# Attention ahead of two expert layers: pooled items of the next batch dealt out between tile items, fewer unread products, keys on a second queue

**Profiler page.** How to read it: one execution, slowest core, us unless ns; L and a number is a source line. 1 busy time by engine, 2 the same in 40 slices (tenths; PEclk the granted TensorE clock), 3 DMA queues, 4 the chain that set the end, 5 groups by cost and what they waited for, 6 DMA issues and landing times.

```text
span 946.7 us, 19340 instructions
## 1 busy us (share of the span) xinstructions
PE 883.0 (93%) x7228; PEld 785.6 (83%) x7228; DVE 646.4 (68%) x1818; ACT 329.5 (35%) x1041; POOL 144.0 (15%) x182
## 2 busy tenths in 40 slices
PE   7999999982299999999999999999999999999996
PEld 7688878771298889999899989898898998999995
DVE  4475858448778976877787766667777877775432
ACT  2666777733154143123214211331241142143111
POOL 4653736310100010010011001100100110020001
PEclk9589999775599999999999999999999999999998
DMA  7666471014453340212213020302122130231000
GB/s 161 150 145 173 103 173 49 19 52 134 136 166 114 100 141 2 89 55 90 90 35 113 1 90 26 111 13 90 52 90 85 37 112 1 90 109 37 1 1 34
DMA packets 122629, 77.29 MB, mean 82 GB/s; under 512 B 64232, under 2 KB 105192, under 8 KB 122536
## 3 DMA queue, kind: packets, MB, share of 16 engines
q1 hardware_dynamic: 119368, 65.83, 25.2%
q0 software_dynamic: 3168, 10.23, 3.4%
HBM read 66.59 MB, written 9.44 MB: 80 GB/s over the span
## 4 chain that ended last, share of the span: by engine, by line
PE 86%; DVE 7%; ACT 3%; issue 2%; DMA 1%; SPq 1%; POOL 0%; DVEq 0%; ACTq 0%; POOLq 0%
PE banks L936 22%; PE banks L937 20%; PE banks L938 20%; PE banks L954 3%; PE banks L258 3%; PE banks L307 2%; PE banks L359 2%; PE banks L270 2%; PE banks L330 2%; ACT prob L527 2%; PE banks L945 1%; PE banks L301 1%; PE banks L980 1%; PE banks L345 1%; PE banks L371 1%
## 5 line engine op out<-in xcount | busy, mean ns | idle before, releaser
L1446 ACT CAST hid<-act 128x256 fp32r<-128x256 f32 (+1 forms) x128 | 55.5, 434 | 326.5 <-DVE act L1275 326.5
L936 PE MATMUL banks<-xy,win 128*128 128x256 f32 (+1 forms) x480 | 143.9, 300 | 0.0
L938 PE MATMUL banks<-xy,win 128*128 128x256 f32 (+1 forms) x480 | 142.1, 296 | 0.0
L937 PE MATMUL banks<-xy,win 128*128 128x256 f32 (+1 forms) x480 | 142.0, 296 | 0.0
L1273 DVE TENSOR_SCALAR neg<-banks,alph 128x256 f32<-128x256 f32 (+1 forms) x128 | 66.1, 517 | 93.7 <-PE banks L938 81.5
L936 PE MATMUL banks<-wout,hid 128*128 128x512 f32 x288 | 116.2, 403 | 0.5 <-DVE hid L1281 0.5
L937 PE MATMUL banks<-wout,hid 128*128 128x512 f32 x288 | 113.4, 394 | 0.0
L938 PE MATMUL banks<-wout,hid 128*128 128x512 f32 x288 | 112.8, 392 | 0.0
L1481 POOL DMA_INDIRECT rows<-x_rows,id_new x24 | 23.2, 966 | 514.6 <-DVE id_new L1240 509.7
L936 PEld LDWEIGHTS banks<-xy,win 128*128 128x128 f32 x480 | 91.2, 190 | 4.9
L937 PEld LDWEIGHTS banks<-xy,win 128*128 128x128 f32 x480 | 91.2, 190 | 3.9
(11 more groups left out here) (202 smaller groups left out, 1892.9 us busy)
## 6 DMA issues: line engine op xcount, KB each, us to landing
raw<-in_moe_w SPq DMA_DIRECT2D x128, 256.0 KB, 3.3
qn<-in_q SPq DMA_DIRECT2D x48, 96.0 KB, 2.5
kn<-in_k SPq DMA_DIRECT2D x48, 96.0 KB, 2.5
vn<-in_v SPq DMA_DIRECT2D x4, 1152.0 KB
x_rows<-xs SPq DMA_DIRECT2D x24, 192.0 KB, 2.4
raw<-in_moe_w_in SPq DMA_DIRECT2D x16, 256.0 KB, 3.2
raw<-in_moe_w_out SPq DMA_DIRECT2D x16, 256.0 KB, 3.8
vw<-in_v SPq DMA_DIRECT2D x16, 204.0 KB
```

Of the source, the lines that this page charges most:

```text
L936: nc.tensor.matmul(out_ap, a_hi, b_hi, start=start, stop=False)
L937: nc.tensor.matmul(out_ap, a_lo, b_hi, start=False, stop=False)
L938: return nc.tensor.matmul(out_ap, a_hi, b_lo, start=False, stop=stop)
L1446: nc.scalar.copy(hid[:, (FC + j) % 3, 0, 0:CHUNK[k]], act[:, j % 2, 0:CHUNK[k]]).then_inc(h_hi, 1)
```

**Starting point.**

- time, median of 3 (lowest to highest): 953.35 us (952.63 to 963.37)
- span of the profiled execution: 946.7 us
- TensorE busy: 883.0 us (93%)
- VectorE, ScalarE, GpSimd busy: 646.4, 329.5, 144.0 us
- chain that ended last: TensorE 86%, VectorE 7%, ScalarE 3%

**Task.**

```python
q_d = q.reshape(B, H, Sd, 4, D).mean(axis=3)      # k_d, v_d the same; Sd = 144
out_up = np.repeat(sm_attn(q_d, k_d, v_d), 4, axis=2)
mask = np.abs(pos[:, None] - pos[None, :]) < 4
scores = np.where(mask, scale * q @ k.T, -1e9)    # full length, a band of 7
out_local = softmax(scores) @ v
attn_out = out_up + out_local                     # 2304 rows of 512
x = moe(attn_out)       # logits = x @ w_gate, greedy assignment with a capacity, relu(x @ w1) @ w2
return moe2(x)          # x @ w_in, leaky by alpha, @ w_out
```

**Modification.** The plan of items: the first batch's pooled items still stand first, and from then on the pooled item x - 1 of batch b + 1 follows the tile item x of batch b, for x from 1 to 4. So the last batch's six tile items stand alone. The next batch's "qk" units come two in each step, starting five steps ahead of its first pooled item. The pooled output gets a second buffer. The unread product ahead of a flip is left out after the first six items. The first half of the heads' keys of batch 0 is loaded by ScalarE's queue, and ScalarE makes one copy of a single number before its first real work. In the queue of SyncE, loads of batch b + 2 move ahead of windows and stores.

```diff
--- before.py
+++ after.py
@@ -26,10 +26,15 @@
 
 
     def __init__(self, B, HP, NT, LAG, RING):
-        NI = HP + NT
-        items = [("pooled", b, x) if x < HP else ("local", b, x - HP) for b in range(B) for x in range(NI)]
+        items = [("pooled", 0, x) for x in range(HP)]
+        for b in range(B):
+            for x in range(NT):
+                items.append(("local", b, x))
+                if b + 1 < B and 1 <= x <= HP:
+                    items.append(("pooled", b + 1, x - 1))
         NU = len(items)
         self.items = items
+        self.at = {item: u for u, item in enumerate(items)}
         self.steps = []
 
         def qk(b, hp, units):
@@ -38,10 +43,7 @@
                 self.steps.append(("pool", b, hp))
 
         all_four = [(0, 0), (0, 1), (1, 0), (1, 1)]
-        QK_AT = [[(0, 0), (0, 0), (0, 0), (0, 2), (2, 4), (4, 7), (7, 10), (10, 13), (13, 16), (16, 16)],
-                 [(0, 0)] + [(2 * n, 2 * n + 2) for n in range(2 * HP)] + [(16, 16)]]
         for t in range(-LAG, NU + 3):
-            b, s = t // NI, t % NI
             first = {-LAG: (0, 1), 1 - LAG: (2,), 2 - LAG: (3,)}.get(t, ())
             for hp in first:
                 qk(0, hp, all_four)
@@ -61,12 +63,15 @@
                 self.steps += [("flip_x", t - 2, 0), ("gate", t - 2, 0)]
             if 0 <= t - 1 < NU:
                 self.steps.append(("apply", t - 1, 0))
-            if 0 <= b < B - 1:
-                first, last = QK_AT[b > 0][s]
-                for n in range(first, last):
-                    qk(b + 1, n // 4, all_four[n % 4:n % 4 + 1])
-            if 0 <= b < B - 1 and 3 <= s < 9:
-                self.steps.append(("pool_v", b + 1, s - 3))
+            for b in range(1, B):
+
+                opens = self.at["pooled", b, 0]
+                n = t - (opens - LAG - 2)
+                if 0 <= n < 2 * HP:
+                    qk(b, n // 2, all_four[2 * (n % 2):2 * (n % 2) + 2])
+                n = t - (opens - 2)
+                if 0 <= n < 6:
+                    self.steps.append(("pool_v", b, n))
 
         self.flips = []
         for st in self.steps:
@@ -122,12 +127,11 @@
     SCALE = 1.0 / float(D) ** 0.5
     LAG = 3
     NB = 4
-    NI = HP + NT
     RING = 3
     assert S % T == 0 and HALF * 2 == SD and HP <= NB and 4 * W <= 512 and 2 * SD <= 512
 
     PLAN = AttentionPlan(B, HP, NT, LAG, RING)
-    ITEMS, STEPS = PLAN.items, PLAN.steps
+    ITEMS, STEPS, AT = PLAN.items, PLAN.steps, PLAN.at
 
     qn = sb("qn", [T, R, H, D], F32)
     kn = sb("kn", [T, R, H, D], F32)
@@ -146,7 +150,7 @@
     inverse = sb("inverse", [T, NB, H], F32)
     pT = sb("pT", [W, 2, 2, HP * T], F32)
     pdT = sb("pdT", [HALF, 2, 2, 2, SD], F32)
-    odT = sb("odT", [128, HP, SD], F32)
+    odT = sb("odT", [128, 2, HP, SD], F32)
     xs = sb("xs", [T, 2, DM], F32)
     xT = sb("xT", [128, 3, DC, T], F32)
     wg = sb("gate_w", [128, DC, E], F32)
@@ -193,13 +197,16 @@
         who, n = PLAN.emptied(*st)
         e.wait_ge(emptied_sem[who], n)
 
+    def load_half(e, dst, src, b, half):
+
+        heads = slice(half * H // 2, (half + 1) * H // 2)
+        for r in range(R):
+            e.dma_start(dst[:, r, heads], src[b, heads, r * T:(r + 1) * T].rearrange("h p d -> p h d")
+                        ).then_inc(qk_in[half], 16)
+
     def load_qk(e, b, half):
-
-        heads = slice(half * H // 2, (half + 1) * H // 2)
-        for dst, src in ((qn, q), (kn, k)):
-            for r in range(R):
-                e.dma_start(dst[:, r, heads], src[b, heads, r * T:(r + 1) * T].rearrange("h p d -> p h d")
-                            ).then_inc(qk_in[half], 16)
+        load_half(e, qn, q, b, half)
+        load_half(e, kn, k, b, half)
 
     def load_v(e, b):
         e.dma_start(vn[:].rearrange("p h a r d -> p h (a r d)"), vv[b]).then_inc(vn_in, 16)
@@ -222,30 +229,29 @@
             load_qk(e, b, half)
 
     def sync(e):
-        load_qk(e, 0, 0)
+        load_half(e, qn, q, 0, 0)
         load_qk(e, 0, 1)
         load_v(e, 0)
+        load_next_qk(e, 1, 0)
         e.wait_ge(pads_made, 4)
         load_windows(e, 0)
         e.dma_start(wg[:], w_gate.rearrange("(c p) e -> p c e", p=128)).then_inc(wg_in, 16)
-        load_next_qk(e, 1, 0)
         load_next_qk(e, 1, 1)
         e.wait_ge(pooled_v, 2)
         load_v(e, 1)
         for b in range(B):
+            load_next_qk(e, b + 2, 0)
             if b + 1 < B:
                 e.wait_ge(applied, b * NT)
                 load_windows(e, b + 1)
-            load_next_qk(e, b + 2, 0)
             for j in range(2):
                 store_x(e, b, j)
             load_next_qk(e, b + 2, 1)
-            for j in range(2, 4):
-                store_x(e, b, j)
+            store_x(e, b, 2)
             if b + 2 < B:
                 e.wait_ge(pooled_v, 2 * (b + 2))
                 load_v(e, b + 2)
-            for j in range(4, NT):
+            for j in range(3, NT):
                 store_x(e, b, j)
         for s in x_stored:
             e.wait_ge(s, 16 * (B * NT // 2))
@@ -315,7 +321,7 @@
         kind, b, x = ITEMS[u]
         pe_bank_free(e, "flip", u, g)
         bank = pF[PLAN.place["flip", u, g] % RING]
-        if g == 0:
+        if g == 0 and u < HP + 2:
             pe_fill(bank, 1)
         e.wait_ge(normed, 2 * u + g + 1)
         if kind == "pooled":
@@ -343,7 +349,7 @@
             for r in range(2):
                 for g in range(2):
                     last = nc.tensor.matmul(bank[64 * g:64 * g + 64, 0:SD], vd[:, b % 2, 2 * x + g, r, :],
-                                            pdT[:, u % 2, g, r, :], start=(r == 0), stop=(r == 1),
+                                            pdT[:, x % 2, g, r, :], start=(r == 0), stop=(r == 1),
                                             skip_group_check=True)
             last.then_inc(flipped, 1)
         else:
@@ -357,7 +363,7 @@
                 for g in range(2):
                     h = 2 * hp + g
                     last = nc.tensor.matmul(pO[64 * g:64 * g + 64, hp * T:(hp + 1) * T],
-                                            vw[:, b % 2, x, h * D:(h + 1) * D], pT[:, u % 2, g, hp * T:(hp + 1) * T],
+                                            vw[:, b % 2, x, h * D:(h + 1) * D], pT[:, x % 2, g, hp * T:(hp + 1) * T],
                                             start=True, stop=True)
             last.then_inc(applied, 1)
 
@@ -413,7 +419,7 @@
         e.wait_ge(flipped, PLAN.flipped("qk", b, unit))
         if b >= 2 and (t, hp) == (0, 0):
 
-            e.wait_ge(scored, (b - 1) * NI)
+            e.wait_ge(scored, AT["local", b - 2, NT - 1] + 1)
         dst = qT[:, b % 2, hp, :] if t == 0 else kT[:, b % 2, hp, PAD:PAD + S]
         return engine_copy(dst[:, c * (S // 2):(c + 1) * (S // 2)], pF[PLAN.place["qk", b, unit] % RING][:, 0:S // 2],
                            SCALE if t == 0 else None)
@@ -468,11 +474,11 @@
         if l >= 3:
             e.wait_ge(gated, l - 2)
         if j == 0:
-            wait_emptied(e, "apply", u - 1, 0)
+            wait_emptied(e, "apply", AT["pooled", b, HP - 1], 0)
         nc.vector.tensor_tensor(
             xT[:, j % 3].rearrange("p c (m r) -> p c m r", r=FACTOR),
             pO.rearrange("p (c m r) -> p c m r", c=HP, r=FACTOR),
-            odT[:, :, j * T // FACTOR:(j + 1) * T // FACTOR].unsqueeze(3).to_broadcast([128, HP, T // FACTOR, FACTOR]),
+            odT[:, b % 2, :, j * T // FACTOR:(j + 1) * T // FACTOR].unsqueeze(3).to_broadcast([128, HP, T // FACTOR, FACTOR]),
             ALU.add).then_inc(summed, 1)
 
     def vector(e):
@@ -490,12 +496,13 @@
             elif kind == "normalize":
                 dve_invert(e, u)
             elif kind == "flip" and ITEMS[u][0] == "local":
-                local = u // NI * NT + ITEMS[u][2]
+                _, b, j = ITEMS[u]
+                local = b * NT + j
                 e.wait_ge(flipped, PLAN.flipped("flip", u, x))
                 if local >= 2:
 
                     e.wait_ge(applied, local - 1)
-                nc.vector.tensor_copy(pT[:, u % 2, x, :], pF[PLAN.place["flip", u, x] % RING][0:W, 0:HP * T]
+                nc.vector.tensor_copy(pT[:, j % 2, x, :], pF[PLAN.place["flip", u, x] % RING][0:W, 0:HP * T]
                                       ).then_inc(emptied_dve, 1)
             elif kind == "apply" and ITEMS[u][0] == "local":
                 dve_add(e, u)
@@ -531,7 +538,9 @@
         last.then_inc(exped, 1)
 
     def scalar(e):
+        load_half(e, kn, k, 0, 0)
         e.wait_ge(pads_made, 2)
+        nc.scalar.copy(consts["spare_act"][:], kT[0:1, 0, 0, 0:1])
         for kind, u, x in STEPS:
             pooled = kind in ("flip", "apply") and ITEMS[u][0] == "pooled"
             if kind == "qk" and x[2] == 1:
@@ -540,17 +549,18 @@
                 act_exp(e, u)
             elif kind == "flip" and pooled:
                 e.wait_ge(flipped, PLAN.flipped("flip", u, x))
-                if ITEMS[u][2] >= 2:
-
-                    e.wait_ge(flipped, PLAN.flipped("apply", u - 2, 0))
```

(19 more changed lines are left out.)

**Predicted.** TensorE was taken to set the pace in the attention, the first 210 us. Savings of 8 (products), 4 (pauses), 4 (clock) and 1.5 us (start) summed to 17.5 us, giving 936 us, range 925 to 949.

**After the run.** Change in run time: +7.1%.

| | before | after |
|---|---|---|
| median | 952.99 us (949.3 to 963.37, 4 runs) | 1023.05 us (1017.03 to 1027.6, 4 runs) |
| ratio, 95% interval | | 1.0706 [1.0618, 1.0793]: slower |
| span of the profiled execution | 946.7 us | 1015.3 us |

The kernel is 7% slower. Single executions of one kernel differ by up to 4%; the ratios given here leave the most disturbed ones out, the medians do not.

What follows compares the result with a forecast made beforehand.

Steps and rivals of the forecast that it cites:

- Pooled items no longer four in a row: At the attention's three batch turns: TensorE's pauses vanish, 4 us; the clock stays up after the last turn, 4 us.
- The strongest way to the other side: Early attention: TensorE waits, half clock lasts through another batch, 955 us, or 975 us if two; no chance of its own.
- 34 fewer products: In the attention: leaving out 34 of 74 unread 128x128 products on TensorE, about 0.3 us each, saves 8 us.
- The start: At the kernel's start: a second queue for the keys and an early spare ScalarE copy save some 1.5 us.

**Why the prediction was wrong.**

I forecast 936 us (925 to 949) and gave slower by over 2% a chance of 0.05; it took 1023.05 us.

**The main cause.** The change deals the pooled items of the next batch out between tile items, and it lets the pooled scores of each head pair follow that pair's last key transposes in the very next step. TensorE then waits for two copies and two 0.75 us reductions, 28.1 us in twelve new waits of 2.1 to 2.9 us, and TensorE's granted clock, mostly full between 60 and 180 us before (0.96, 1.00 and 0.98 in windows of 40 us), stood at 0.59, 0.63 and 0.67 in them. The proof is in three runs of the changed kernel. With the projections (the transposes of the next batch's q and k) one step earlier and nothing else it took 955.47 us. With the late projections kept, but six unread products issued ahead of each of the twelve waits, 968.07 us, although TensorE had 72 more products to do; their 18 us took the place of 17 us of waiting, so the 55 us gained are the clock's. With the other two waits mended (on the logits and on a store) and the projections left late, 1020.27 us.

**How the 68 us split.** The new waits of TensorE, 28.1 us on the pooled keys and 4.5 us on the logits, are less than half of it. Most of the rest is the clock's. From 20 us to the first product of the routing, the end of the attention, the changed kernel was granted 0.65 of full speed over 264 us, so some 92 us of full speed were withheld; in the kernel before it was 0.85 over 196 us, some 29 us. That difference of 63 us and the waits overlap (a wait at half clock is in both), and the old order's own waits and 34 products are gone, so the numbers aren't to be added up.

**"Pooled items no longer four in a row: no pauses at the turns, 4 us, and the clock kept up, 4 us."** This is the step that failed, in sign and size: in place of a gain of 8 us the new schedule brought twelve waits of 28.1 us in all and the half clock around them, together most of the 70 us between the medians. I counted the pauses that the old order had at its turns (waits of 0.56 to 1.19 us) and took them as gained, but didn't look for the ones that the new order makes. In the diff they could be read: the schedule of "qk" units and the step of the pooled scores are both given by step number, and they came out one apart. Before, at least one whole step of other work lay between for every head pair. The second new wait was of the same kind: the first apply of a batch waits until VectorE has copied the gate's logits of the batch before out of the same bank, and the four pooled items that hid it were moved away. With the projections mended this was the largest wait left (6.8 us in three), and copying the logits first took the kernel from 955.47 to 941.77 us.

**"The strongest way to the other side: TensorE waits early for the projections while transfers are dense; 955 us, 975 us if two batches are hit."** Right that it waits and that the clock then stays low, wrong about whom it waits for and how often. No wait on a transfer of q or k grew after the start. The waits were on VectorE, and one came with every dealt item, in all three batches, so the price wasn't that of one batch but of the whole attention.

**"34 fewer products, 8 us."** Not seen. Putting them back moved the changed kernel from 1023.05 to 1031.4 us, the one with earlier projections from 955.47 to 968.94, the one with earlier projections and the pooled items dealt out one tile later from 952.23 to 953.01, and the one with three store buffers from 943.62 to 937.32. Leaving them out of the kernel before gave a ratio of 1.0041 [0.9960, 1.0123]. The first two pairs fit a cost of about 8 to 13 us, the other three fit none. At full clock one product holds TensorE for about 0.3 us (101.15 to 101.47 us in the kernel before), so the price of each was right as far as it goes. What they do besides costing time stays open; the length of the half clock at the start differs by tens of us between executions and covers a term of this size.

**"The start, 1.5 us."** 1.1 us at the first batch's last pooled scores, in the kernel before with the new start alone. Right in size, and without weight.

**What the order is worth when mended.** With the projections one step earlier and the logits copied first, the dealt order took 941.77 us, 0.9859 [0.9787, 0.9930] of the kernel before; with three store buffers and the products too, 937.32 us, 0.9835 [0.9779, 0.9892]. So the order is sound, but that the prediction's 936 us lies near the last of these numbers is luck: that kernel has three edits that the change had not, and no run shows that its gain is made of the terms that were added up.

**What to carry to other kernels.**

When an order of work is changed, write down for every producer and consumer the number of steps between them, before and after, and look at those that became zero; the pauses that disappear are in the profile, those that appear are only in the plan. Price a pause on TensorE not by its own length but with the stretch of half clock that may follow it: here, in the kernel with earlier projections and the logits first, 2.8 us of waiting were followed by some 27 us at half clock, some 14 us lost. If a wait can't be moved, work of no use issued ahead of it can be cheaper than idling (72 products bought 55 us), and moving the producer one step earlier is better still.

**What the runs showed of the hardware.**

TensorE's granted clock, 1.00 of 2.4 GHz or 0.50 of it (1.2 GHz), fell to half at most of the pauses of 2.1 us and more that met it full: ahead of one of 2.14 us six transposes took 0.72 us, behind it 1.22 us. The fall isn't tied to the end of the pause. At that one it came some 0.5 us after TensorE had stopped, at another of 2.81 us 0.9 us after it had started again. And some long pauses were survived, among them one of 2.51 us in the kernel with only the projections earlier (clock 1.00 from there, at 192 us, to 200 us), and one of 2.87 us in the changed kernel (1.00 until a second pause, of 1.43 us, had ended 4 us later, and half from 1 to 2 us after that).

Behind the single pauses of 0.6 us that were left once the logits were copied first it stayed full. Two of 0.60 and 0.69 us close together, at 84 and 86 us of the kernel before, were followed by a short dip (0.66 between 85 and 90 us). Pauses of 1.1 to 1.5 us went either way: behind one of 1.19 us at 178 us of the kernel before the clock stood at 0.50 from 179 us on, and behind one of 1.47 us at 86 us of the kernel with the pauses filled it stayed at 1.00. So no clean limit can be drawn from these runs. That waits between bursts of products bring the clock down is what the Trainium skill says in TensorE: Matmul & The Clock Gate, section HAM oscillation; the trace agrees. Its sentence there on the length of gap to avoid would let pauses of 2.1 to 2.9 us pass, and here the measurement decides: most of those that met full clock brought it down.

Unexpected was how long the half clock lasts with TensorE fully busy. It lasted 27 us behind the pause of 2.81 us, in which TensorE waited for a bank that ScalarE couldn't empty before a store was done. At the start of the attention it lasted until about 39 us in the profiled execution of that same kernel and until about 82 us in that of the kernel with a third store buffer, there with TensorE busy for 10.00 of 10.00 us in window after window. Such a stretch runs its products at half speed, so 40 us more of it are an estimated 20 us of time. This is the likeliest source of the scatter between executions of one kernel (939.2 to 975.51 us for the kernel before with the change's new start, whose mean clocks ran from 0.961 down to 0.913), though only one execution of each kernel has a trace to see it in. What ends such a stretch was not found.
